# The causal mask of an attention stage moves from VectorE's maximum pass to TensorE's score accumulation

### What does this kernel compute?

```
scores = scale * (q @ k.T)
cum    = cumsum(log(clip(f, 1e-4, 1)))
scores = where(above_diagonal, -1e9, scores + cum[:, None] - cum[None, :])
attn   = exp(scores - max(scores)); attn /= sum(attn) + 1e-9
out    = attn @ v                      # per head, 576 x 64
x      = moe(out); result = softplus(x @ w_in) @ w_out
```

### What does the change do?

The mask becomes a 128x128 bfloat16 tile, and a bfloat16 identity of 128x128 is added. After the two passes of every unit, TensorE adds the mask to the diagonal part of each block with one more matmul (identity times mask, five per head, four of 128 columns and one of 64). VectorE's fused operation becomes a plain maximum that reads the scores and writes only the negated maximum; the small memset beside it goes. ScalarE's exponential takes the scores with a scale of one. VectorE no longer waits for the constants; GpSimd prepares one tile more, and a mask of 128 columns where it was 640.

```diff
@@ -187,7 +187,8 @@
         ident = at("ident", [P, P], F32, CB)
         tri = at("tri", [P, P], F32, CB + 512)
         ones = at("ones", [P, P], F32, CB + 1024)
-        mask = at("mask", [P, START[-1] + P], BF16, WK + 38976)
+        identb = at("identb", [P, P], BF16, CB + 1536)
+        maskb = at("maskb", [P, P], BF16, CB + 1792)
         sumsq = at("sumsq", [P, NBLK], F32, CB + 2688)
         early_sq = at("early_sq", [P, 2, 8], F32, CB + 2784)
         negmax = at("negmax", [P, 2, 8], F32, CB + 2912)
@@ -461,16 +462,17 @@
             pool.memset(q2[:, :, S:SPAD].bitcast(F32), 0.0).then_inc(pads_set, 1)
             pool.memset(q1[:, :, S:SPAD].bitcast(F32), 0.0).then_inc(pads_set, 1)
             pool.memset(ident[:, :], 0.0).then_inc(ident0, 1)
+            pool.memset(identb[:, :], 0.0).then_inc(ident0, 1)
             pool.memset(ones[:, :], 1.0).then_inc(ident0, 1)
-            pool.memset(mask[:, :], 0.0).then_inc(ident0, 1)
-            pool.wait_ge(ident0, 3)
+            pool.memset(maskb[:, :], 0.0).then_inc(ident0, 1)
+            pool.wait_ge(ident0, 4)
 
             pool.wait_ge(f_ready, 1)
-            pool.affine_select(out=ident[:, :], in_=ident[:, :], compare_op=ALU.not_equal, fill=1.0, base=0,
-                               pattern=[[-1, P]], channel_multiplier=1).then_inc(const_ready, 1)
-
-            tail = mask[:, START[-1]:START[-1] + P]
-            pool.affine_select(out=tail, in_=tail, compare_op=ALU.is_ge, fill=-1e9, base=0,
+            for m in (ident, identb):
+                pool.affine_select(out=m[:, :], in_=m[:, :], compare_op=ALU.not_equal, fill=1.0, base=0,
+                                   pattern=[[-1, P]], channel_multiplier=1).then_inc(const_ready, 1)
+
+            pool.affine_select(out=maskb[:, :], in_=maskb[:, :], compare_op=ALU.is_ge, fill=-1e9, base=0,
                                pattern=[[-1, P]], channel_multiplier=1).then_inc(const_ready, 1)
 
             pool.affine_select(out=tri[:, :], in_=ones[:, :], compare_op=ALU.is_gt, fill=0.0, base=0,
@@ -508,7 +510,7 @@
                 pool.wait_ge(kl_done, h + 1)
 
 
-            pool.wait_ge(const_ready, 3)
+            pool.wait_ge(const_ready, 4)
             pool.wait_ge(q2_ones, 1)
             pool.wait_ge(pads_set, 2)
             pool.wait_ge(ppad_set, 1)
@@ -605,7 +607,7 @@
                     for i in blocks:
                         m, w = SIZE[i], WIDTH[i]
                         ins = act.activation(p_sb[0:m, s % 2, PCOL[i]:PCOL[i] + w], ps[0:m, SCOL[i]:SCOL[i] + w],
-                                             ACT.Exp, bias=negmax[0:m, s % 2, i:i + 1], scale=-1.0)
+                                             ACT.Exp, bias=negmax[0:m, s % 2, i:i + 1])
                     ins.then_inc(probs_ready, 1)
 
             def evac(h, s, n):
@@ -878,17 +880,13 @@
                 nv.tensor_copy(enb[64:P, :, E:2 * E], src[64:P]).then_inc(enb_ready, 1)
 
             def maxima(h, s, units):
-                if isinstance(h, int) and h == 0 and units[0] == 0:
-                    dve.wait_ge(const_ready, 3)
                 for u in units:
                     blocks = UNITS[u]
                     dve.wait_ge(scores_ready, h * NU + (u + 1))
-                    nv.memset(negmax[:, s % 2, NB + u:NB + u + 1], 0.0)
                     for i in blocks:
                         m, w = SIZE[i], WIDTH[i]
-                        sc, z = ps[0:m, SCOL[i]:SCOL[i] + w], START[-1] - START[i]
-                        ins = nv.tensor_tensor_reduce(sc, sc, mask[0:m, z:z + w], scale=-1.0, scalar=3.0e38,
-                                                      op0=ALU.add, op1=ALU.min, accum_out=negmax[0:m, s % 2, i:i + 1])
+                        ins = nv.tensor_reduce(negmax[0:m, s % 2, i:i + 1], ps[0:m, SCOL[i]:SCOL[i] + w], AX.X,
+                                               ALU.max, negate=True)
                     ins.then_inc(max_ready, 1)
 
             def evac(h, s, n):
@@ -1330,7 +1328,7 @@
             pe.wait_ge(warm_set, 1)
             for _ in range(WARM):
                 pe.matmul(bank(7), warm_sb[:, 0:P], warm_sb[:, :], start=True, stop=True)
-            pe.wait_ge(const_ready, 3)
+            pe.wait_ge(const_ready, 4)
             pe.wait_ge(pads_set, 2)
 
             def scores(h, s, turn):
@@ -1353,8 +1351,11 @@
                         pieces = [(0, w)] if w <= 512 else [(0, 256), (256, w)]
                         for n, (q, k) in enumerate(passes):
                             for lo, hi in pieces:
-                                ins = pe.matmul(ps[:, a + lo:a + hi], q[:, d:d + P], k[:, lo:hi], start=(n == 0 and (a + lo) // 512 not in opened), stop=(n == 1), **kw)
+                                pe.matmul(ps[:, a + lo:a + hi], q[:, d:d + P], k[:, lo:hi], start=(n == 0 and (a + lo) // 512 not in opened), stop=(n == 1 and hi <= d), **kw)
                                 opened.add((a + lo) // 512)
+                    for i in blocks:
+                        w, a, d = WIDTH[i], SCOL[i], START[i]
+                        ins = pe.matmul(ps[:, a + d:a + w], identb[:, :], maskb[:, 0:w - d], start=False, stop=True, **kw)
                     ins.then_inc(scores_ready, 1)
 
             def transposes(h, s, n):
```

### Where does the old version spend its time?

One profiled execution on the slowest core, in us unless ns is written; L12 is line 12 of the kernel. 1 busy time (PEld: TensorE's weight loads), 2 busy tenths in 40 slices (PEclk: granted clock), 3 DMA queues, 4 the chain that ended last, 5 costly groups with the idle time before them and its releaser, 6 DMA issues.

```text
span 957.7 us, 17093 instructions
## 1 busy us (share of the span) xinstructions
PE 928.7 (97%) x5380; PEld 819.6 (86%) x5381; DVE 559.7 (58%) x1404; ACT 403.5 (42%) x694; POOL 320.0 (33%) x167
## 2 busy tenths in 40 slices
PE   7999999999897999999999999999999999999997
PEld 4999999889886788888888889898999989899896
DVE  7677778897675666565667654344443444444433
ACT  6577678666543313013331533333333333333332
POOL 7366563353317737436766520100100100100101
PEclk9899999999999999999999999999999999999999
DMA  6674664585256745525676110000000100000000
GB/s 155 182 178 108 173 155 117 115 246 121 83 209 220 222 141 202 181 88 178 219 248 211 36 42 12 34 23 12 34 23 12 41 14 11 33 0 0 34 1 34
DMA packets 56158, 99.26 MB, mean 104 GB/s; under 512 B 23664, under 2 KB 23664, under 8 KB 55600
## 3 DMA queue, kind: packets, MB, share of 16 engines
q1 hardware_dynamic: 38480, 49.61, 19.3%
q10 hardware_dynamic: 14720, 39.60, 12.9%
q0 software_dynamic: 2912, 9.46, 2.7%
HBM read 80.88 MB, written 17.75 MB: 103 GB/s over the span
## 4 chain that ended last, share of the span: by engine, by line
PE 87%; DVE 6%; DMA 3%; issue 3%; SPq 1%; ACT 0%; POOL 0%; DVEq 0%; POOLq 0%; ACTq 0%
PE ps L1623 20%; PE ps L1636 20%; PE ps L1564 11%; PE ps L1544 10%; PE ps L1395 9%; PE ps L1379 5%; PE ps L1356 5%; PE ps L1412 2%; PE ps L1553 2%; DMA x_raw<-xs_dram 1%; DMA vT_ring<-vT 1%; PE ps L1526 1%; PE ps L1499 1%; PE ps L1610 1%; DVE tile_meta L1218 1%
## 5 line engine op out<-in xcount | busy, mean ns | idle before, releaser
L1636 PE MATMUL ps<-W,ghl 128*128 128x512 f32 x864 | 215.4, 394 | 1.3 <-DVE ghl L1281 1.3
L545 POOL TENSOR_TENSOR W<-raw,W 128x2048 fp32r<-128x2048 f32 x36 | 165.3, 4616 | 104.8 <-ACT W L772 104.8
L1623 PE MATMUL ps<-yTh,W 128*128 128x384 f32 x768 | 197.6, 338 | 0.0
L1636 PEld LDWEIGHTS ps<-W,ghl 128*128 128x128 f32 x864 | 160.4, 188 | 32.1 <-DVE ghl L1281 1.6
L1275 DVE SCALAR_TENSOR_TENSOR sp_a<-ps,sp_a 128x384 f32<-128x384 f32 x96 | 53.4, 557 | 208.1 <-ACT sp_a L806 208.1
L802 ACT ACTIVATE sp_a<-ps 128x384 f32<-128x384 f32 x96 | 47.3, 492 | 252.4 <-PE ps L1623 248.6
L1623 PEld LDWEIGHTS ps<-yTh,W 128*128 128x128 f32 x768 | 139.9, 188 | 6.9
L583 POOL DMA_INDIRECT out<-out_sb,out_row x18 | 17.3, 961 | 380.9 <-DVE out_sb L1294 378.8
L772 ACT CAST W<-raw 128x2048 fp32r<-128x2048 f32 x36 | 67.1, 1907 | 180.5 <-PE ps L1564 63.8
L1623 PE MATMUL ps<-yTl,W 128*128 128x384 f32 x384 | 129.4, 337 | 0.0
L1395 PE MATMUL ps<-v_ring,pT_sb 128*128 128x100 f32 (+1 forms) x960 | 120.7, 268 | 1.1 <-DVE lgh L920 0.9
(11 more groups left out here) (272 smaller groups left out, 1270.9 us busy)
## 6 DMA issues: line engine op xcount, KB each, us to landing
raw<-w ACTq DMA_DIRECT2D x25, 1024.0 KB, 6.3
qk_raw<-qkT SPq DMA_DIRECT2D x64, 288.0 KB, 4.4
ys_dram<-y_sb SPq DMA_DIRECT2D x21, 256.5 KB, 5.8
x_raw<-xs_dram SPq DMA_DIRECT2D x20, 257.0 KB, 4.7
vT_ring<-vT SPq DMA_DIRECT2D x16, 288.0 KB, 4.9
v_ring<-v SPq DMA_DIRECT2D x32, 128.0 KB, 4.0
first_raw<-w ACTq DMA_DIRECT2D x4, 1024.0 KB, 5.8
raw<-w_in ACTq DMA_DIRECT2D x4, 1024.0 KB, 5.2
```

Of the source, the lines that this page charges most:

```text
L545: pool.tensor_tensor(wcols(par, 1, c), RAW[c][:, :], wcols(par, 0, c).bitcast(F32), ALU.subtract).then_inc(wl_done, 1)
L1623: ins = pe.matmul(bank(f_ % 2, GN), W[:, a:a + P], y[par][:, c, :], start=(m == 0), stop=(m == 3 * DC - 1))
L1636: ins = pe.matmul(bank(2 + k), ghl[:, (f_ + 2) % 4, part, k * P:k * P + P], W[:, a:a + DM], start=(f_ == 0 and m == 0), stop=(f_ == FC2 - ...
```

### How fast was the old version?

| | before |
|---|---|
| median of three runs | 956.89 us (955.31 to 959.45) |
| profiled execution's own time | 959.45 us |
| its span | 957.7 us |
| PE busy | 928.7 us (97%) |
| PEld (weight loads) | 819.6 us (86%) |
| VectorE (DVE) busy | 559.7 us (58%) |
| ScalarE (ACT) busy | 403.5 us (42%) |
| GpSimd (POOL) busy | 320.0 us (33%) |
| chain that ended last | PE 87%, DVE 6%, DMA 3%, issue 3% |

### Did it help?

Run time went up by 0.69%.

| | before | after |
|---|---|---|
| median, 6 runs each | 956.86 us (955.31 to 959.45) | 963.30 us (961.05 to 966.29) |
| ratio, 95% interval | | 1.0069 (1.0057 to 1.0083) |
| profiled span | 957.7 us | 961.4 us |
| DVE busy | 559.7 us | 554.1 us |

The two profiled spans differ by 3.7 us, the medians by 6.4: the part behind the attention stage took 957.7 - 271.3 = 686.4 us in the one profile and 961.4 - 277.7 = 683.7 us in the other. So the whole change is taken from the medians, and its parts from the attention stage.

A forecast was written before the change was run, and what follows sets the result against it. TensorE was taken to set the pace in the attention stage and the phases behind it. 956.9 + 13 (added matmuls) - 3 (waits ended) - 1 (matmuls inside remaining waits) = 965.9, so 966 us, range 958 to 973 us.

The forecast's parts named there:

- The price of the added matmuls: On TensorE in the attention stage: 160 added bfloat16 mask matmuls at 0.08 us each cost 13 us, within 9 to 19 us.
- The upper bound: Most that one added matmul should cost: a load and matmul pair among the transposes, 0.47 / 4 = 0.118 us.
- How much comes back: TensorE's waits in attention: faster VectorE ends 3 us of 9.3 before the transposes; 1 us of matmuls falls into remaining waits.
- What VectorE is spared: On VectorE in attention: 160 accumulator reads of 0.14 us, 22 us, and the memsets go; no large gain from the maximum.
- The start: Before the first scores: the extra constant tile costs nothing, since those scores wait for other things than the constants.
- The way to the other side: Attention stage: matmuls cost only 9 us, faster VectorE removes 9.3 us of waits and about 2 us more, ending at 955 us.

### Why was the prediction right, and which terms were off?

The prediction was 966 us with a range of 958 to 973, slower by over 0.5% at 0.76; the kernel took 963.3 us for 956.9. **The cause of the slowdown is the five mask matmuls per head on TensorE, the engine that paces most heads of the attention stage.** They lengthen a head from 6.80 to 7.22 us. With the matmuls alone, VectorE's old operation kept, the kernel took 965.24 us, 0.9% over the kernel before. Issued twice, the head took 7.49 us and the kernel 971.05 us; in fp32r, 7.34 us and 966.14 us. The time follows what stands on TensorE each time, while VectorE had the same work in the last two and in the changed kernel.

**The price of the added matmuls: right.** It was put at 0.08 us each, 13 us for 160, between the columns alone (0.057 us from a warm-up matmul) and a pair of load and matmul among the transposes (0.118 us). Measured: 0.42 / 5 = 0.084 us, 13.4 us. The Trainium skill, "TensorE: Matmul & The Clock Gate", section "Back-to-back issue gap", gives about 81 ns for a sustained pair at 128 columns; the first set's mean is near it. The same section of the Trainium skill gives about 56 ns for an isolated gap; this is near the second set's 0.27 / 5 = 0.054 us, although each of these matmuls has a weight load of its own too. What the argument did not see is that 0.084 us is two things: about 0.05 us for a mask matmul itself, and 0.17 us per head, 0.03 us for each of the five, in the fp32r score matmuls behind the mask, which take 0.32 us to the next one instead of 0.23 and 0.20 instead of 0.12. That the forecast's 0.08 us met the sum is in part luck: it was a value between two bounds, not a price of these parts. The upper bound was read a little high as well: 0.47 us is the length of four loads that overlap, and they start 0.11 us apart.

**How much comes back: undersized, 4 us forecast, 7 us measured.** This is why the time lies 2.7 us below the point forecast. The forecast gave 3 us to a faster VectorE and 1 us to matmuls that fall into remaining waits, and nothing to the clock. Measured, it is about 1, 4 and 1.6 us. Heads with the token routing on VectorE are paced by VectorE: one of them took 7.78 us before, 7.67 us with the change, and 7.79 us with the matmuls and VectorE's old operation together, so the matmuls were free in it. Over the 28 intervals of the stage, the time above that of heads paced by TensorE was 11.4 us before, 5.8 us with the matmuls and the old operation, and 4.6 us with the change. The last step, 1.2 us, is the lighter operation; by the medians it is 965.24 - 963.30 = 1.9 us. Of the first step, 5.6 us, the clock is 1.6 us: before, a stretch of TensorE's work behind a wait of 1.95 us ran at a granted clock of 0.50 (1.2 GHz) and took 4.49 us, and the same work took 2.89 us at 1.00 (2.4 GHz) with the matmuls added, with either operation on VectorE. The other 4.0 us are absorbed: added matmuls that ran where TensorE would have waited.

The clock's part rests on single profiles. The lower clock shows within these intervals once in the kernel before and twice in the one with the lighter operation and no mask (behind waits of 1.49 and 1.82 us), and in none of the five with mask matmuls, one of which waited 1.54 us at the same place. The mean granted clock of further executions points the same way: its median was 0.991 in 11 of the kernel before and 0.995 in 39 of the changed one, where one stretch like the one above lowers it by about 0.002 (an estimate: 1.6 us lost of 957). Where in those executions it fell isn't recorded.

**What VectorE is spared: wrong.** The prediction counted 160 accumulator reads of 0.14 us, 22 us. VectorE's busy time fell by 5.6 us, and by 11.1 us (565.2 to 554.1) between the two kernels with mask matmuls that differ in its operation alone; why these two differences are not the same is open. In the timeline before, an accumulator read started at 204.36 us, and so did the operation of the next block: the read runs beside it. By the starts of what follows, the three blocks ahead of a copy take 1.38 us before (164.87 to 166.25) and 1.26 us after (171.80 to 173.06), the two behind it 1.23 and 1.10: 0.25 us per head. The plain maximum is not a much cheaper instruction either: 530 ns in the mean against 565, as it still reads every score from PSUM. That point was foreseen.

**The start: wrong, without an effect that the runs can tell.** The extra constant was said to cost nothing because the first scores wait for other things. They started at 12.14 us instead of 11.00, because the added GpSimd operation pushed the zeroing of the probabilities' padding onto a cast that the first scores wait for. Undone, they started at 10.96 us and the ratio to the kernel before was 1.0068 for 1.0069. In that profile the stage ended 1.2 us earlier, but the part behind it took 2.7 us more, and 1 us is below what the scatter of its four times (961.6 to 966.9 us) lets one see. Head 2's scores had started only 0.40 us late.

**The way to the other side** asked for matmuls at 0.057 us, 9 us in all, and for a faster VectorE that gives back 11 us. The first would hold for a second set of matmuls but not for the first; the second is out by the 1 to 2 us just named. With VectorE's part alone and no mask at all, the attention stage took 245.0 us against 244.5: about 2 us came off most of its heads, and one head with a longer wait for a load and a stretch at the lower clock gave them back. Even undisturbed, 2 us would not have paid for the matmuls.

### What carries over to other kernels?

Ask which engine paces each repetition before work is moved between two engines: here TensorE paced the majority of the heads and paid in full, and the engine that was relieved had slack in those same heads. A wait row shows the slack only as it is; what can be absorbed is read from repetitions that are longer than the shortest of their kind, once the granted clock behind each long wait has been looked at, since work at the lower clock is no slack. Take what an instruction costs from the starts of its neighbours, not from its own duration, wherever parts of it overlap with the next one.

### What did the runs show of the hardware?

- **A bfloat16 weight load isn't run ahead of fp32r matmuls.** Behind the fp32r score matmuls the first bfloat16 load of the first unit started 0.35 us after the load before it (147.06 after 146.71 us), where the next fp32r load came 0.18 us after in the kernel before (155.39 after 155.21) and in the run with the mask in fp32r (148.57 after 148.39). In the three units it started 0.17, 0.23 and 0.11 us after the last score matmul (146.89, 147.48, 148.49 us), which has 384, 512 and 256 columns; by the warm-up's 0.228 us for 512 columns these take 0.17, 0.23 and 0.11 us (an estimate), so the load seems to wait for the matmul's last column. A second bfloat16 load followed 0.02 us later. The mask matmul itself was not late by it (0.68 us into the head with either type). The Trainium skill, "TensorE: Matmul & The Clock Gate", section "Step-by-step: what each phase is for", says that loads are pulled ahead of running matmuls when the row groups don't conflict or the load goes to the background weight buffer; the fp32r rows agree, the bfloat16 rows show loads that were not. Which condition they fail was not tried.
- **The lower clock comes behind some waits of 1.5 to 2 us and not behind others.** Over the 3 us that followed, the granted clock was 0.50 behind a wait of 1.95 us, 0.58 behind 1.82 us and 0.53 behind 1.49 us (1.2 GHz for most or all of them), and stayed at 1.00 behind waits of 1.41 and 1.54 us. One such stretch costs 1.6 us: the same matmuls and loads took 4.49 us in it and 2.89 us outside.
- **A small fp32r pair costs more than a bfloat16 one of the same shape**, 0.106 us against 0.084 us in the mean of a head's five (one of them of 64 columns), with what they add to the score matmuls behind them; a second bfloat16 set adds 0.054 us each.
- **VectorE and GpSimd held each other up at the start.** In VectorE's and GpSimd's timeline of the changed kernel

```profile
4.34 1.47 POOL L478 TENSOR_SCALAR_AFFINE_SELECT tri<-ones 128x128 f32<-128x128 f32 x1
4.43 1.28 DVE L832 TENSOR_TENSOR_SCAN cum<-f_log,fzero 32x576 f32<-32x576 f32 x1
...
5.75 1.47 DVE L834 CAST cum_hl<-cum 32x576 fp32r<-32x576 f32 x1
5.76 1.16 POOL L481 MEMSET p_sb<- 128x1280 f32 x1
```

the selection of `tri` took 1.47 us beside the scan, where it took 0.28 us before, and the cast took 1.47 us beside the memset, where it took 0.45. With the identity built last the memset ran beside the scan instead, both in their usual 1.15 and 1.28 us. The Trainium skill, "SBUF — State Buffer", section "Who interferes with whom", says that a VectorE instruction with two SBUF inputs contends with GpSimd instructions that read SBUF, not with those that only write, and that a cast in a two-port mode can be shut out for the length of a GpSimd instruction; the three pairs here agree.
